# Attention, routed experts and a gated convolution: the gate's columns multiplied into V

### What is the reference?

```python
# attention: B, H, S, D = 4, 8, 576, 64; heads 0-3 window 32, heads 4-7 every 4th key of the last 128
scores = scale * q @ k^T, masked
attn = exp(scores - max); attn /= attn.sum(-1) + 1e-9
x = (attn @ v) as [B, S, 512]
# routed experts
logits = x @ w_gate                       # 8 columns
local_gate = sigmoid(x @ w_local)         # 1 column
e = argmax(logits[s]) if s == 0 or local_gate[s] < 0.5 else previous e
out[s] = softmax(logits[s])[e] * (relu(x[s] @ w1[e]) @ w2[e])
# third layer
out = (sigmoid(causal_conv5(x)) * (x @ w_val)) @ w_out
```

### What does the change do?

The gate is applied to V instead of x. Per batch, the 9 gate columns of each head are multiplied with V transposed, which the host lays out as a new input of 128 rows (two heads) by 608 keys per pair, 32 output rows per pair, in two halves of 304 keys. The four pairs write to partitions 0, 32, 64 and 96. ScalarE copies the product to SBUF, TensorE transposes it in six windows of 128 keys, and VectorE copies 9 columns per head behind the 65 of V. The products with V are now 74 columns wide, and a second multiply with the reciprocal of the sum gives each head's logits, which are summed once per half batch. The transposes of x, their copies and the gate products are gone. Batch 0 is done in three groups (pair 0, pair 1, pairs 2 and 3), at the steps 0, 3 and 6; the other batches at the steps 10, 20 and 32. The splits of the first expert's weights no longer wait for the logits.

```diff
-VPAIR = NQ * 2 * OUTC
+VPAIR = NQ * 2 * VCOLS          # VCOLS = 65 + 9
+GATED_V = ((0, (0,)), (0, (1,)), (0, (2, 3)), (1, tuple(range(PAIRS))), (2, tuple(range(PAIRS))),
+           (3, tuple(range(PAIRS))))
+GATED_V_STEP = (0, 3, 6, 10, 20, 32)
...
             def load_first_v(n):
+                sp.dma_start(vT[:, n, :], v_t[0, n]).then_inc(vt_first[n], 16)
...
+            def load_vt(b):
+                po.wait_ge(vg_multiplied, b + 2)
+                po.dma_start(vT[:, :, :], v_t[b].rearrange("n p s -> p n s")).then_inc(vt_loaded, 16)
...
             def split_first(c):
-                if c % 2 == 0:
-                    po.wait_ge(logits_ready, c // 2 + 1)
...
             def norm(m):
...
+                d.tensor_tensor((lg_plain if h < 4 else lg_heads)[:, PW * i:PW * (i + 1), heads, :],
+                                o[:, :, OUTC:VCOLS].rearrange("p (t h) c -> p t h c", h=2),
+                                rden[:].rearrange("p (t h) -> p t h", h=2).unsqueeze(3)
+                                .broadcast_to([QB, PW, 2, LOGC]), ALU.mult).then_inc(lg_scaled, 1)
+                if n % 2 == 1 and i == PAIR_STEPS - 1:
+                    sum_logits(b, n)
...
-            def take_logits(m):
...
+            def sum_logits(b, n):
+                dve.wait_ge(lg_scaled, STEPS * b + PAIR_STEPS * (n + 1))
+                if n < PAIRS // 2:
...
+                    d.reduce_sum(lg_dil[:], lg_heads[:].rearrange("p t h c -> p t c h"), AX.X).then_inc(dil_summed, 1)
                 else:
...
+                    d.reduce_sum(logits[:, NQ * b:NQ * (b + 1), :], lg_plain[:].rearrange("p t h c -> p t c h"), AX.X
+                                 ).then_inc(logits_ready, 1)
+            def take_gated_v(g):
+                b, pairs = GATED_V[g]
+                dve.wait_ge(vg_transposed, g + 1)
...
+                for n in pairs:
...
+                    got = bank[:, 6:8, :].rearrange("p b (t x) -> p (b t) x", x=PAIRS * GCOLS)
+                    got = got[:, 0:NQ, n * GCOLS:(n + 1) * GCOLS].rearrange("p t (h c) -> p t h c", h=2)
+                    d.tensor_copy(vwin[:, b % 2, n, :, :, OUTC:VCOLS], got[:, :, :, 0:LOGC]).then_inc(vg_taken, 1)
...
-            def copy_x(j):
...
+            def copy_gated_v(g):
+                pairs = GATED_V[g][1]
+                rows = slice(GCOLS * pairs[0], GCOLS * (pairs[-1] + 1))
+                act.wait_ge(vg_multiplied, g + 1)
...
+                a.copy(vgT[rows].rearrange("p (g t) -> p g t", g=2), bank[rows, 6:8, 0:KEYS // 2]).then_inc(vg_copied, 1)
...
             def times_v(j):
...
+                if i == 0:
+                    pe.wait_ge(vg_taken, PAIRS * b + n + 1)
...
-                    ins = mm(bank[0:QB, 4 + j % 2, u * OUTC:(u + 1) * OUTC], probsT[:, j % 2, u * QB:(u + 1) * QB],
+                    ins = mm(bank[0:QB, 4 + j % 2, u * VCOLS:(u + 1) * VCOLS], probsT[:, j % 2, u * QB:(u + 1) * QB],
                              vwin[:, b % 2, n, PW * i + u // 2, u % 2, :], start=True, stop=True)
...
-            def transpose_out(j):
...
-            def gate_logits(j):
...
+            def multiply_gated_v(g):
...
+                for half in range(2):
+                    at = slice(half * KEYS // 2, (half + 1) * KEYS // 2)
+                    for n in pairs:
+                        ins = mm(bank[n * GCOLS:(n + 1) * GCOLS, 6 + half, 0:KEYS // 2], wg[:, n, :], vT[:, n, at],
+                                 start=True, stop=True)
+                ins.then_inc(vg_multiplied, 1)
+            def transpose_gated_v(g):
...
+                for t in range(NQ):
+                    at = t % 4 * PAIRS * GCOLS
+                    ins = tr(bank[:, 6 + t // 4, at + rows.start:at + rows.stop], vgT[rows, t * QB:t * QB + KB],
+                             ident[rows, rows])
+                ins.then_inc(vg_transposed, 1)
...
-            for s in range(ALL_STEPS + 5):
+            for s in range(ALL_STEPS + 2):
                 if s < ALL_STEPS:
                     scores(s)
                 if 1 <= s <= ALL_STEPS:
                     transpose_probs(s - 1)
...
-                if 3 <= s <= ALL_STEPS + 2:
-                    transpose_out(s - 3)
-                if s >= 4 and s < ALL_STEPS + 4:
-                    gate_logits(s - 4)
+                if s - 1 in GATED_V_STEP:
+                    transpose_gated_v(GATED_V_STEP.index(s - 1))
+                if s in GATED_V_STEP:
+                    multiply_gated_v(GATED_V_STEP.index(s))
```

More of the change, by code:

```diff
@@ L34 @@
 OUTC = HD + 1
+VCOLS = OUTC + LOGC
+GCOLS = 32
+KEYS = WINDOW + SEQ
 SCALE = 0.125
@@ L72, in residue_pieces, with build @@
     return out
-def build(nc, q_t, k_t, v_win, w_gates, w1, w2, w_val, conv_t, w_out, out):
+def build(nc, q_t, k_t, v_t, v_win, w_gates, w1, w2, w_val, conv_t, w_out, out):
     ctx = ExitStack()
@@ L123, in build @@
         x_dil = hole("x_dil", [QB, NQ, MODEL // 2], F32)
-        vwin = rest("vwin", [128, 2, PAIRS, NQ, 2, OUTC], F32)
+        vwin = rest("vwin", [128, 2, PAIRS, NQ, 2, VCOLS], F32)
         shifted = rest("shifted", [QB, 2, UNITS, KB], F32)
@@ L131, in build @@
         rden = rest("rden", [QB, UNITS], F32)
-        xT_sb = rest("xT_sb", [128, 2, PW * QB], F32)
-        lg_plain = rest("lg_plain", [QB, NQ, LOGC], F32)
+        lg_plain = rest("lg_plain", [QB, NQ, HEADS // 2 + 1, LOGC], F32)
+        lg_heads = rest("lg_heads", [QB, NQ, HEADS // 2, LOGC], F32)
         lg_dil = rest("lg_dil", [QB, NQ, LOGC], F32)
-        lg_back = rest("lg_back", [QB, NQ, LOGC], F32)
+        wg = rest("wg", [128, PAIRS, GCOLS], F32)
+        vT = rest("vT", [128, PAIRS, KEYS], F32)
+        vgT = rest("vgT", [128, KEYS], F32)
         warm = rest("warm", [128, 512], BF16)
@@ L259, in build @@
         small_loaded = sem("small_loaded")
+        taps_loaded = sem("taps_loaded")
         qk_loaded = [[sem(f"qk_loaded{i}_{n}") for n in range(PAIRS)] for i in range(2)]
@@ L276, in build @@
         lg_loaded = sem("lg_loaded")
[L277 to L280, removed]
+        vt_first = [sem(f"vt_first{n}") for n in range(PAIRS)]
+        vt_loaded = sem("vt_loaded")
+        vg_multiplied = sem("vg_multiplied")
+        vg_copied = sem("vg_copied")
+        vg_transposed = sem("vg_transposed")
+        vg_taken = sem("vg_taken")
+        lg_scaled = sem("lg_scaled")
+        dil_summed = sem("dil_summed")
         logits_ready = sem("logits_ready")
@@ L426, in store_dil @@
                                  x_dil[m:m + n].rearrange("p (x t) c -> p t x c", x=2)[:, t]).then_inc(dil_stored, 16)
-                sp.wait_ge(lg_taken, STEPS * b + STEPS // 2)
+                sp.wait_ge(dil_summed, b + 1)
                 lgs = batch_of(lg_dram, b)
@@ L435, in store_dil @@
                     sp.wait_ge(logits_ready, b)
-                sp.dma_start(lg_back[:, :, :], lgs.rearrange("o (t p) c -> p (o t) c", p=QB)).then_inc(lg_loaded, 16)
+                sp.dma_start(lg_plain[:, :, HEADS // 2, :], lgs.rearrange("o (t p) c -> p (o t) c", p=QB)).then_inc(lg_loaded, 16)
             def store_plain(b):
@@ L443, in _ @@
             load_first(0, q_too=False)
+            sp.dma_start(wg[:, :, :], w_gates.rearrange("p (k e) -> p k e", k=PAIRS)).then_inc(small_loaded, 16)
             load_first(1, q_too=False)
-            sp.dma_start(wg[:, :, :], w_gates.rearrange("p (k e) -> p k e", k=KD)).then_inc(small_loaded, 16)
-            sp.dma_start(convw[:, :, :], conv_t.rearrange("p (k t) -> p k t", k=KD)).then_inc(small_loaded, 16)
+            sp.dma_start(convw[:, :, :], conv_t.rearrange("p (k t) -> p k t", k=KD)).then_inc(taps_loaded, 16)
             load_first_v(1)
@@ L641, in _ @@
                 for n in range(PAIRS):
+                    if n == (2 if b == 1 else 0):
+                        load_vt(b)
                     load_pair(b, n)
@@ L779, in norm @@
                 b, n, i = place_of(m)
-                o = bank[0:QB, 4 + m % 2, 0:UNITS * OUTC].rearrange("p (u c) -> p u c", c=OUTC)
+                o = bank[0:QB, 4 + m % 2, 0:UNITS * VCOLS].rearrange("p (u c) -> p u c", c=VCOLS)
                 dve.wait_ge(pv_done, m + 1)
@@ L813, in mask_and_max @@
                         accum_out=negmax[:, j % 2, u:u + 1]).then_inc(shifted_done, 1)
-            def take_logits(m):
[L817 to L822, removed]
+            def sum_logits(b, n):
+                dve.wait_ge(lg_scaled, STEPS * b + PAIR_STEPS * (n + 1))
+                if n < PAIRS // 2:
+                    if b > 0:
@@ L823, in take_logits @@
                         dve.wait_ge(lg_stored, 16 * len(QUERY_PIECES) * b)
-                    if n == 2 and i == 0 and b > 0:
-                        dve.wait_ge(logits_ready, b)
-                    d.tensor_copy(part, got).then_inc(lg_taken, 1)
-                else:
-                    dve.wait_ge(lg_taken, m - PAIR_STEPS + 1)
-                    d.tensor_tensor(part, got, part, ALU.add).then_inc(lg_taken, 1)
-                if n == PAIRS - 1 and i == PAIR_STEPS - 1:
```

(93 more changed lines are left out.)

4 lines of the change are left out of this document (2 added, 2 removed).

### What does the profiler show before the change?

The page is one execution under the profiler, slowest core; times in us unless marked ns, Lnnn a source line. Parts: engine busy times, 40 slices in busy tenths (PEclk is TensorE's granted clock), DMA queues, the critical chain, the costliest instruction groups (busy, mean ns, idle before and its releaser), DMA issues.

```text
span 566.8 us, 10093 instructions
## 1 busy us (share of the span) xinstructions
PE 544.1 (96%) x3285; PEld 463.6 (82%) x3285; DVE 258.9 (46%) x849; ACT 216.4 (38%) x505; POOL 297.7 (53%) x212
## 2 busy tenths in 40 slices
PE   7999999988699999999999999999997899999997
PEld 4899999975588888888888888888886798999986
DVE  2777777768322122122112123112115599989700
ACT  3877777751121122122112112112114455654332
POOL 7227666001684789350789865988705335622210
PEclk9999999997899999999999999999998699999999
DMA  9778698138699969882676996797514411311012
GB/s 258 241 213 309 160 375 243 49 74 297 205 317 334 337 230 373 319 247 73 230 256 238 337 304 216 245 395 261 171 39 136 136 29 56 102 48 39 38 74 93
DMA packets 55316, 114.79 MB, mean 203 GB/s; under 512 B 9504, under 2 KB 17696, under 8 KB 54880
## 3 DMA queue, kind: packets, MB, share of 16 engines
q1 hardware_dynamic: 34624, 55.66, 29.5%
q0 software_dynamic: 13584, 45.37, 24.5%
q10 hardware_dynamic: 7056, 13.05, 6.9%
HBM read 90.65 MB, written 23.41 MB: 201 GB/s over the span
## 4 chain that ended last, share of the span: by engine, by line
PE 94%; DVE 2%; ACT 1%; issue 1%; DMA 1%; ACTq 0%; DVEq 0%; PEldq 0%; POOLq 0%
PE bank L1234 63%; PE bank L1255 8%; PE bank L1277 5%; PE bank L1400 4%; PE bank L1241 3%; PE bank L1264 3%; PE bank L1300 2%; PE bank L1371 2%; PE bank L1463 2%; PE bank L1289 1%; DMA x_in<-x_tokens,token_idx 1%; PE bank L1443 0%; ACT hidden L1136 0%; ACT h_high L1147 0%; DVE h_low L1000 0%
## 5 line engine op out<-in xcount | busy, mean ns | idle before, releaser
L617 POOL TENSOR_TENSOR w_low<-stage,w_high 128x2048 fp32r<-128x2048 f32 x28 | 129.0, 4610 | 20.1 <-DMA stage<-in_moe_w 9.2
L1083 ACT ACTIVATE probs<-shifted,negmax 96x128 f32<-96x128 f32 x192 | 66.5, 395 | 29.8 <-PE bank L1264 19.1
L1234 PE MATMUL bank<-w_high,x_high 128*128 x184 | 74.3, 404 | 1.7 <-DVE x_low L984 1.7
L1234 PE MATMUL bank<-w_high,h_high 128*128 x184 | 73.7, 401 | 0.0
L1234 PE MATMUL bank<-w_low,x_high 128*128 x184 | 72.4, 394 | 0.0
L1234 PE MATMUL bank<-w_high,x_low 128*128 x184 | 72.4, 393 | 0.0
L984 DVE TENSOR_TENSOR x_low<-bank,x_high 128x512 fp32r<-128x512 f32 x25 | 17.3, 691 | 120.0 <-ACT x_high L1130 120.0
L1234 PE MATMUL bank<-w_high,h_low 128*128 x184 | 71.9, 391 | 0.0
L1234 PE MATMUL bank<-w_low,h_high 128*128 x184 | 71.8, 390 | 0.0
L1130 ACT CAST x_high<-bank 128x512 fp32r<-128x512 f32 x25 | 14.7, 588 | 138.9 <-PE bank L1371 138.9
L1147 ACT CAST h_high<-bank 128x512 fp32r<-128x512 f32 x50 | 26.9, 590 | 103.3 <-PE bank L1400 97.5
(11 more groups left out here) (194 smaller groups left out, 1118.9 us busy)
## 6 DMA issues: line engine op xcount, KB each, us to landing
stage<-in_moe_w SPq DMA_DIRECT2D x32, 1024.0 KB, 7.5
w_high<-in_moe_w POOLq DMA_DIRECT2D x21, 1024.0 KB, 9.3
y_sorted<-y_sb ACTq DMA_DIRECT2D x25, 256.0 KB, 4.4
x_sorted<-gathered SPq DMA_DIRECT2D x21, 256.0 KB, 5.3
x_in<-x_sorted ACTq DMA_DIRECT2D x21, 256.0 KB, 4.3
vwin<-in_v POOLq DMA_DIRECT2D x3, 1560.0 KB, 9.7
out<-o_sb SPq DMA_DIRECT2D x18, 256.0 KB, 2.0
kT<-in_k POOLq DMA_DIRECT2D x24, 152.0 KB, 4.1
```

The lines of the kernel that those rows point to most:

```text
L617: g.tensor_tensor(low, stage[:, c % 2, :], high.bitcast(F32), ALU.subtract).then_inc(split_done, 1)
L1083: a.activation(probs[:, j % 2, u, :], shifted[:, j % 2, u, :], ACT.Exp, bias=negmax[:, j % 2, u:u + 1], scale=-1.0).then_inc(exp_done, 1)
L1234: ins = mm(dst, l, r, start=first and i == 0, stop=last and i == 2)
```

### How long did it take before?

| | |
|---|---|
| median of 3 runs | 567.82 us |
| profiled execution, own time | 568.9 us |
| its span | 566.8 us |
| mean granted TensorE clock | 0.975 |
| TensorE busy | 544.1 us (96%) |
| VectorE busy | 258.9 us (46%) |
| ScalarE busy | 216.4 us (38%) |
| GpSimd busy | 297.7 us (53%) |
| DMA | 114.79 MB, mean 203 GB/s |

### Faster or slower?

The kernel now needs 3.2% more time.

The changed kernel took 586.32 us (median of 4 runs, 585.71 to 587.92) beside 567.32 us before: ratio 1.0319, 95% interval 1.0294 to 1.0344, some 18 us slower. The profiled execution has a span of 584.3 us (566.8 before), 17.5 us more.

| us from the start | before | after | difference |
|---|---|---|---|
| step 0 | 7.4 | 6.9 | -0.5 |
| step 12 | 35.2 | 48.5 | +13.3 |
| step 32 | 82.5 | 92.7 | +10.2 |
| step 33 | 84.9 | 103.6 | +18.7 |
| step 47 | 118.0 | 135.4 | +17.4 |

The account below looks back on a forecast made before the run. TensorE was taken to bound the attention stage at 2.37 us per step, VectorE after the change. The terms: 567.8 - 17.5 - 1.5 + 12 + 2 = 563 us; predicted 563.5 us, range 556 to 572.

Parts of the forecast that it names:

- column groups that don't overlap: Rival, gate products with V: each batch pays up to 3.3 us more, time 575 us; slower by over 0.5% given 0.23.
- shorter steps: Attention steps: 1.98 us per step, a saving of 0.38 us x 46 = 17.5 us.
- tail after the last step: After the last attention step: a transpose, a copy and a product go, saving 1.5 us.
- gate folded into V: Gated V in attention: 2.3 us each for three batches, 5 us for the first in three parts; 12 us.
- transfers: Batch 0's V transposed and wider V, first 20 us: 5 us more of transfer, 2 us counted as stalls.
- the step: Attention step: TensorE loses 0.46 us, leaving 1.91; 74 columns add little; VectorE then limits at 1.98 us.
- the column groups: Products of V with the gate: if four column groups run at once, a batch costs TensorE 1.1 us.

### Why was the prediction wrong?

It gave 563.5 us; measured were 586.32, outside its range and on the other side. The mechanism that it feared most, column groups that don't overlap, did not occur. The account, as worked out from the starts of the steps in the two traces (a plain step takes 1.98 us on average over all 29 of them):

| term | forecast | measured, us |
|---|---|---|
| shorter steps | -17.5 | -17.5 (47 intervals between starts, 1.98 instead of 2.35) |
| sum over heads on VectorE | 0 | +3.1 (five steps of 2.6) |
| first scores | 0 | -0.5 (they start at 6.9 instead of 7.4) |
| tail after the last step | -1.5 | -1.5 (last step's start to last logits, 8.1 to 6.6) |
| gate folded into V | +12 | +18.6 (six groups: five taken at 3.08, one at 3.20) |
| start of batch 0 | in the 2 below | +3.8 (steps 0 to 2 took 12.8; three plain steps and a group are 9.0) |
| its second and third group | in the 2 below | +1.3 (4.05 and 3.4 instead of 3.08 each) |
| transfers | +2 | +8.7 (steps 32 and 33 took 15.7; two plain steps and a group are 7.0) |
| behind the last logits | 0 | +1.6 |

The terms add up to 17.6 us, the spans differ by 17.5, and the forecast had -5. The prices are read from one trace of each kernel, and the start above all differs from run to run.

**The main cause** is that the change turns a cheap piece of TensorE's steady work into six bursts that TensorE waits for, and adds 5 MB of loads that come in one after the other with what the stage already loaded. The bursts cost 18.6 us, more than the shorter steps and the tail give when the sums over heads are taken off (15.9). Three more such bursts, with no byte more to load, made the kernel 8.9 us slower; in the trace of that run the two undisturbed ones cost 3.1 and 3.3 us. The stall for a load at step 32 and the disturbed groups of batch 0 cost 13.8 us more; without them the kernel would have come out some 4 us slower by this account, not 17.5.

**Right: the step.** It was said that TensorE's 0.46 us for x's transposes and the gate products go, that 74 columns cost no more than 65, and that VectorE then limits a step at 1.98 us. A plain step takes 1.98 us, and the eight passes with V 0.67 instead of 0.66 us. The steps alternate: 1.88 us with VectorE back to back, and 2.11 us in which it waits 0.30 us for the products with V. Left out was the sum over heads on VectorE, now the limiting engine: 0.53 to 0.62 us in every sixth step, 3.1 us where it shows (two of the eight sums fall into steps with a group, one behind the last step). The diff showed it.

**Right: the column groups.** Products of one, two and four pairs with the gate take 1.14, 1.15 and 1.16 us.

**Mis-sized: the groups, 12 us against 18.6.** The forecast had 2.3 us for each of batches 1 to 3 and 5 us for the three groups of batch 0 together, with the work of three busy engines overlapping; those three are 9.2 us at the plain price. The transposes stand one step behind the products in TensorE's order, and ScalarE comes to its copy only after two exponentials and another copy, so TensorE stands 1.1 to 1.2 us per group. Batch 0's cut into three parts tripled this, since a group costs about the same whatever number of pairs it has. With the transposes a step later one group fell from 3.0 to 2.4 us in the trace, but that kernel's time did not move measurably. With two groups instead of three for batch 0, its first products a step later and another order of its first loads, all together, the time fell by 3.3 us, give or take 3.

**The step that failed most: transfers as 2 us of stalls.** In their place the trace has 13.8 us: 8.7 at step 32, 3.8 at the start and 1.3 in the other groups of batch 0, part of it waiting and part the lower clock. The 2 us were worked out from the first 20 us alone, where the DMA engines were seen at 0.94. The new loads by themselves cost little there: the kernel before with nothing but the new loads, which nothing read, started step 12 at 34.5 us, no later than without them. It lost its time later, 13 us in all, when the round trip of the logits through DRAM stood behind bulk loads: VectorE waited 8.7 us for it, and TensorE then had half its clock for some 14 us. (GpSimd also waited for each of these loads to land, which the changed kernel does not do, so the 13 us are not the changed kernel's price.) In the changed kernel the same pressure showed at another place. GpSimd, which issues loads in order, stood 8.8 us for an expert's weights; V transposed of the last batch was issued at 82.95 us and landed 18.4 us later; TensorE waited 6.7 us and had the lower clock until 107 us. That load brought forward alone gave nothing, the filling of spare rows moved one batch later alone nothing either (each left the other wait), and both together 7.0 us. What counts is when each load lands against the step that waits for it.

**Not foreseen: the clock at the start.** The first gate product waited 1.0 us for the gate's columns, until 9 us, ahead of the scores of step 1, and TensorE had the lower clock until 21.9 us. With 13 matmuls of zeros in these waits the clock stayed at 1.00 from 8 to 20 us, step 12 started 3.3 us sooner, and the kernel took 582.15 us, 6 us less by the ratios with an uncertainty of 4. But one kernel without the zeros, whose first steps are the changed kernel's, started step 10 at 38.6 us, against 41.5 in the changed kernel's trace and 38.2 with the zeros. So the clock's cost at the start varies from run to run, and that the zeros remove it every time is not shown. The Trainium skill, TensorE: Matmul & The Clock Gate, section HAM oscillation, describes waits for transfers that send TensorE back to its lower clock. The stretch at step 32 agrees, where the clock fell 2.2 us into a wait of 6.7; at the start it fell 0.3 us into the wait, so that this wait was the reason is not shown.

**What stays open.** The 1.6 us behind the last logits were not looked into; runs of one kernel spread over 2 us. And of the version with two groups, the moved transfers, the zeros and the later transposes (572.88 us, ratio 1.0097), it is not shown which of its small waits makes up the rest: putting the weight splits later replaced some waits with others and gave nothing (1.012).

### What carries over to other kernels?

When a change takes a little from every step and puts back a burst per batch, price the burst with the hand-overs between engines in their program order, not with the busy times: here 1.9 us of TensorE's work cost 3.0 us. Price new loads at each place where they are issued, by what else lands in the same 20 us and by what the issuing queue stands behind, and look for small round trips through DRAM in the same stretch. Loading alone, with nothing that reads it, added to the old kernel is a cheap experiment: here it showed 13 us. Its own waits differ from the new kernel's, though, so it shows the danger and not the price: with one of these loads some 5 us later it cost 8 us.

### What did the runs show of the hardware that was not expected?

- 5 MB of loads that nothing reads cost 13 us (ratio 1.0243), because a round trip of 20 KB of logits through DRAM was late among them: the load could be issued only 9.0 us behind the last store instead of 2.2, and then took 10.4 us to land instead of 3.4.
- A wait of TensorE costs more than itself: behind the stall from 48 to 53 us in that kernel the granted clock was 0.50 from 52 to 66 us, although TensorE was busy for 11.5 of these 14 us, and without a break from 56 us on.
- The record of the clock is not everything: in the kernel before it reads 1.00 in the first 20 us, yet the eight passes of the first two steps' scores took 3.70 us, 0.46 each, twice the 0.23 of later ones.
- A gain at the start can vanish at a later wait for a load: the trace of the kernel with the later transposes began step 10 2.8 us sooner than the changed kernel's, but waited 8.9 us instead of 6.7 at step 32, and its last logits came only 2.0 us sooner.
